# Attention and the w3 product in one block, pair 0's score parts in banks of their own

**Profile.** The page is one execution under the profiler, slowest core; times in us unless marked ns, Lnnn a source line. Parts: engine busy times, 40 slices in busy tenths (PEclk is TensorE's granted clock), DMA queues, the critical chain, the costliest instruction groups (busy, mean ns, idle before and its releaser), DMA issues.

```text
span 1043.0 us, 16716 instructions
## 1 busy us (share of the span) xinstructions
PE 1014.5 (97%) x5927; PEld 933.6 (90%) x5928; DVE 443.0 (42%) x935; ACT 368.3 (35%) x681; POOL 533.9 (51%) x424
## 2 busy tenths in 40 slices
PE   6999999898999999999999999999999999999996
PEld 5899999787989898989899998889898989899895
DVE  6788888674224233332425652222232223222221
ACT  5999988843212222222224413212121212111110
POOL 8689999530000202020202136968778887878752
PEclk9999999999999999999999999999999999999998
DMA  8787886292970101010301166262717163634303
GB/s 174 165 199 193 208 209 169 73 282 75 367 298 2 61 0 61 0 61 0 127 15 62 52 222 177 79 180 69 193 32 217 23 191 70 191 71 141 41 8 45
DMA packets 73682, 125.27 MB, mean 120 GB/s; under 512 B 13073, under 2 KB 30609, under 8 KB 73634
## 3 DMA queue, kind: packets, MB, share of 16 engines
q1 hardware_dynamic: 64594, 103.74, 33.8%
q0 software_dynamic: 8960, 20.61, 9.9%
q10 hardware_dynamic: 80, 0.29, 0.1%
HBM read 78.73 MB, written 36.67 MB: 111 GB/s over the span
## 4 chain that ended last, share of the span: by engine, by line
PE 74%; DVE 1%; ACT 0%; POOLq 0%; issue 0%; DVEq 0%
PE ps_turn L1639 13%; PE ps_x L1615 10%; PE ps_b L1615 10%; PE ps_a L1686 10%; PE ps_x L1704 9%; PE ps_b L1686 9%; PE ps_small L1639 8%; PE ps_a L1595 2%; PE ps_small L1587 1%; PE ps_turn L1577 1%; PE ps_small L1569 0%; POOLq L894 0%; PE ps_small L1570 0%; DVE y_tile L1380 0%; DVE w_raw L1545 0%
## 5 line engine op out<-in xcount | busy, mean ns | idle before, releaser
L1142 POOL DMA_INDIRECT expert_rows<-x_rows,slot_idx x36 | 41.7, 1158 | 307.6 <-DVE slot_idx L1515 298.5
L1199 POOL DMA_INDIRECT out<-y_tile,out_rows x40 | 63.3, 1581 | 76.1 <-DVE y_tile L1380 71.5
L1242 ACT CAST xT_high<-ps_a 128x512 fp32r<-128x512 f32 x40 | 23.3, 587 | 190.3 <-PE ps_a L1595 190.3
L1317 ACT COPY prod<-ps_a 128x384 f32<-128x384 f32 x48 | 23.0, 480 | 163.7 <-PE ps_b L1686 163.7
L1522 DVE TENSOR_TENSOR prod<-ps_b,prod 128x384 f32<-128x384 f32 x48 | 26.8, 557 | 125.5 <-ACT prod L1317 125.5
L1615 PE MATMUL ps_b<-xT_high,w_high 128*128 128x256 f32 (+3 forms) x256 | 77.5, 303 | 0.0
L1639 PE MATMUL ps_turn<-wo_high,hT_high 128*128 128x512 f32 x192 | 76.2, 397 | 1.2 <-DVE hT_low L1371 1.2
L1615 PE MATMUL ps_x<-xT_high,w_high 128*128 128x256 f32 (+3 forms) x256 | 76.9, 300 | 0.0
L1615 PE MATMUL ps_x<-xT_low,w_high 128*128 128x256 f32 (+3 forms) x256 | 76.8, 300 | 0.0
L1615 PE MATMUL ps_x<-xT_high,w_low 128*128 128x256 f32 (+3 forms) x256 | 76.8, 300 | 0.0
L1615 PE MATMUL ps_b<-xT_high,w_low 128*128 128x256 f32 (+3 forms) x256 | 76.8, 300 | 0.0
(11 more groups left out here) (271 smaller groups left out, 3011.7 us busy)
## 6 DMA issues: line engine op xcount, KB each, us to landing
spare<-e_w SPq DMA_DIRECT2D x16, 1024.0 KB, 5.3
w_raw<-e_w SPq DMA_DIRECT2D x16, 1024.0 KB, 8.8
expert_rows<-zeros SPq DMA_DIRECT2D x8, 1290.0 KB, 15.3
ex_rows<-expert_rows SPq DMA_DIRECT2D x40, 258.0 KB, 4.1
k_raw<-kT SPq DMA_DIRECT2D x31, 288.0 KB, 4.9
out<-zeros SPq DMA_DIRECT2D x11, 512.0 KB, 10.3
q_raw<-qT SPq DMA_DIRECT2D x16, 288.0 KB, 4.5
q_mix<-q_top SPq DMA_DIRECT2D x16, 288.0 KB, 3.8
```

What stands on the lines that cost most here:

```text
L1142: nc.gpsimd.indirect_dma_start(out=rows_dram, out_offset=bass.IndirectOffsetOnAxis(ap=slot_idx[:, k, t:t + 1], axis=0), in_=x_rows[:, t, : ...
L1199: nc.gpsimd.indirect_dma_start(out=out, out_offset=bass.IndirectOffsetOnAxis(ap=out_rows[:, j:j + 1], axis=0), in_=y_tile[j][:], in_offset ...
L1242: nc.scalar.copy(xT_high[:, :, j * P:(j + 1) * P], ps_xT[j % XS][:].rearrange("p (c t) -> p c t", t=P)).then_inc(xhigh, 1)
L1317: nc.scalar.copy(prod[f % 2][:], ps_a[f % 2][:, 0:G]).then_inc(a_copied, 1)
```

**Timings so far.**

- median of 3 runs: 1044.92 us
- profiled execution, its own time: 1045.19 us
- span of the profile: 1043.0 us
- PE (TensorE) busy: 1014.5 us (97%)
- DVE (VectorE) busy: 443.0 us (42%)
- ACT (ScalarE) busy: 368.3 us (35%)
- POOL (GpSimd) busy: 533.9 us (51%)
- TensorE in the chain that ended last: 74%
- attention, first to last value matmul: to 202.4 us
- w3 product: 205.6 to about 252 us

**Task.**

```python
# q, k, v: (4, 8, 576, 64); keys are seen up to the end of the query's block of 64
scores = q @ k.T / sqrt(64), masked; attn = exp(scores - max) / (sum + 1e-9); x = attn @ v
x = x.transpose(0, 2, 1, 3).reshape(2304, 512)
# w1, w2: (512, 1024), w3: (1024, 1024), w_out: (1024, 512)
x = ((x @ w1) * (x @ w2)) @ w3 @ w_out
# E = 8 experts, the top 2 of noisy_logits for each token, w1: (8, 512, 1024), w2: (8, 1024, 512)
noisy_logits = x @ w_gate + log1p(exp(x @ w_noise)) * noise
out[token] += weight * (relu(x[token] @ w1[e]) @ w2[e])
```

**Modification.** The function `attention` becomes `attention_and_fuse`: the w3 product's instructions follow in the same block, on the same queues, with its tiles at fixed places over attention tiles that are no longer in use (or over raw q and k, once those were read). In the last pair ScalarE makes the high part of the first half of the first w3 block, and of chunks 0 to 3 of w_out, between and after its exponentials; VectorE makes the low parts of chunks 0 to 2. The fused results go to the two shared banks. The last pairs' sums and inverses go through the SyncE queue, the products for them stay on GpSimd. For pair 0 the parts two1, three0 and three1 get banks 0, 1 and 2, and wait for no maximum. The k_again rows of pair 0 are cast by GpSimd and ScalarE, one half each. For pair 1 ScalarE makes the high k of k_again from k_raw, where a transfer took it from k_parts. The filler matmuls of the start change their number and place.

```diff
-            nc.gpsimd.tensor_copy(rows_of(0, 1), staged[1]).then_inc(first_rows, 1)
+            nc.gpsimd.tensor_copy(rows_of(0, 1)[:, 0:PADDED], staged[1][:, 0:PADDED]).then_inc(first_rows, 1)
...
+            act.wait_ge(rows_loaded[1], 32)
+            nc.scalar.copy(rows_of(0, 1)[:, PADDED:2 * PADDED], staged[1][:, PADDED:2 * PADDED]).then_inc(other_rows, 1)
             cast_k(0)
...
+        def part_scores(n, part):
+            i, h = {"two": 2, "three": 3}[part[:-1]], int(part[-1])
+            bank = SHARED + h if n or part == "two0" else SCORES.index(part) - SCORES.index("two1")
+            return i, h, work[:, bank, 0:(i + 1) * P]
...
                 nc.scalar.copy(k_parts[n % OPERANDS][:, :, 0:S], k_raw[n % 2][:]).then_inc(k_cast, 1)
+                if 0 < n < OWN_COPIES:
+                    nc.scalar.copy(k_again[n][0:D, :, 0:S], k_raw[n][0:D]).then_inc(first_k_again, 1)
...
-                each(copy_k, p + 2)
+                if p + 2 >= OWN_COPIES:
+                    each(copy_k, p + 2)
...
-                if part in ("two1", "three0", "three1", "four"):
+                if n and part in ("two1", "three0", "three1", "four"):
                     pe.wait_ge(max_found, at + {"two1": 1, "three0": 2, "three1": 3, "four": 5}[part])
+                elif part == "four":
+                    pe.wait_ge(max_found, 2)
...
-            IDLE = {"one": 2, "two1": 2, "three1": 2, "four": 4}
+            IDLE = {"three1": 1, "four": 6}
...
 # ScalarE, after the units of pair p
+                if p == PAIRS - 1:
+                    act.wait_ge(prefetched, 16 * sum(len(some) for some in prefetch))
+                    act.wait_ge(q_rested, 2 * PAIRS)
+                    act.wait_ge(k_rested, 2 * PAIRS)
+                    cut_w3["high"](0, 0, [0])
                 each(exps, p, "second0")
                 each(exps, p, "second1")
+                if p == PAIRS - 1:
+                    cut_out["high"](0)
                 each(exps, p, "late0")
                 each(copy_max, p + 1, 0)
+                if p == PAIRS - 1:
+                    cut_out["high"](1)
                 each(exps, p, "late1")
                 each(copy_max, p + 1, 1)
+                if p == PAIRS - 1:
+                    for c in (2, 3):
+                        cut_out["high"](c)
+            fuse_on["scalar"](act, range(4, FUSE_CHUNKS))
...
 # VectorE
+                if p == PAIRS - 1:
+                    invert(p - 1)
+                    cut_w3["low"](0, 0, [0])
                 each(low, p, "late0")
...
+                if p == PAIRS - 1:
+                    cut_out["low"](0)
                 each(low, p, "late1")
+                if p == PAIRS - 1:
+                    for c in (1, 2):
+                        cut_out["low"](c)
+            fuse_on["vector"](dve, range(3, FUSE_CHUNKS), lambda: invert(PAIRS - 1))
...
 # in on_vector, ahead of the loop
+        for c in left:
+            if c == half:
+                w3_cut_low(0, 0, [1])
+            out_cut_low(c)
+        invert_last()
+        w3_cut_low(0, 1)
```

More of the change, by code:

```diff
@@ L1 @@
+import functools
+import math
 from contextlib import ExitStack
@@ L15, with attention_and_fuse @@
 KEPT_AT, KEPT = 86016, 12288
+FUSE_AT, FUSE_END = KEPT_AT + KEPT, 152848
 SLOTS = 3
-def attention(nc, qT, kT, v, identity, rows_q, rows_k, xT, prefetch, prefetched, kept, done):
+def attention_and_fuse(nc, qT, kT, v, identity, rows_q, rows_k, xT, prefetch, prefetched, kept, done, fuse):
     PAIRS, D, _, S = qT.shape
@@ L31, in attention @@
     OPERANDS = 3
+    OWN_COPIES = 2
+    FUSE_CHUNKS = fuse.keywords["chunks"]
     UNITS = ("first", "early0", "early1", "second0", "second1", "late0", "late1")
@@ L62, in attention, with operand @@
         at_start = nc.sbuf_base
[L63 to L66, removed]
+        LAST = (PAIRS - 1) % OPERANDS
+        GONE = [u for u in range(OPERANDS) if u != LAST]
+        q_top, q_mix, k_again, k_parts = ([None] * OPERANDS for _ in range(4))
+        def operand(store, name, u, width):
+            store[u] = sb(f"{name}{u}", [P, 2, width], F32R)
+        operand(q_top, "q_top", LAST, S)
+        operand(k_again, "k_again", LAST, PADDED)
+        operand(k_parts, "k_parts", LAST, PADDED)
+        for u in (LAST, GONE[1]):
+            operand(q_mix, "q_mix", u, S)
         pT_high = sb("pT_high", [P, 2, COLUMNS], F32R)
@@ L69, in attention @@
         ident = sb("ident_a", [P, P])
[L70 to L74, removed]
         v_raw = sb("v_raw", [P, TILES, 2, D])
@@ L80, in attention @@
         tmp[1] = [sb(f"tmp_a{h}", [P, S])[:] for h in range(2)]
+        sb("gap_a", [P, (KEPT_AT - (nc.sbuf_base - at_start)) // 4])
+        assert nc.sbuf_base == at_start + KEPT_AT
+        sb("kept_a", [P, KEPT // 4])
+        q_raw = [sb(f"q_raw{u}", [P, 2, S]) for u in range(2)]
+        k_raw = [sb(f"k_raw{u}", [P, 2, S]) for u in range(2)]
+        for u in GONE:
+            operand(k_again, "k_again", u, PADDED)
+            operand(k_parts, "k_parts", u, PADDED)
+            operand(q_top, "q_top", u, S)
+        operand(q_mix, "q_mix", GONE[0], S)
+        assert nc.sbuf_base <= at_start + FUSE_END
         work = ctx.enter_context(nc.psum_tensor("work", [P, 5, 512], F32))
@@ L90, in attention @@
         first_rows = sem("first_rows")
+        other_rows = sem("other_rows")
         first_rows_q = sem("first_rows_q")
@@ L119, in attention @@
         values_done = sem("values_done")
+        fused = [work[:, SHARED + u] for u in range(2)]
+        cut_out, cut_w3, fuse_on = fuse(ctx, fused, values_done, len(UNITS) * PAIRS, out_taken, normalized, PAIRS)
         block = ctx.enter_context(nc.Block())
@@ L168, in load_next_k @@
                 sp.wait_ge(k_rested, 2 * (n - 1))
-                if n == 2:
-                    sp.wait_ge(first_k_again, 1)
+                if n < 2 + OWN_COPIES:
+                    sp.wait_ge(first_k_again, n - 1)
                 load_k(n, sp)
@@ L223, in _ @@
                 each(gather_sums, p - 1)
-                each(copy_k, p + 2)
+                if p + 2 >= OWN_COPIES:
+                    each(copy_k, p + 2)
                 each(spread_inverses, p - 2)
                 each(load_q, p + 3)
-                each(load_v, p + 2)
-                each(copy_q, p + 2)
+                for do in (copy_q, load_v) if p < 0 else (load_v, copy_q):
+                    each(do, p + 2)
                 if 0 <= p - 2 < len(prefetch):
@@ L231, in _, with settle, settle_last @@
                         sp.dma_start(dst, src).then_inc(prefetched, 16)
+            def settle(n):
+                if n == PAIRS - 1:
+                    gather_sums(n)
+                else:
+                    store_inverses(n)
+                    spread_inverses(n)
+            def settle_last():
+                store_inverses(PAIRS - 1)
+                spread_inverses(PAIRS - 1)
+            sp.wait_ge(q_rested, 2 * PAIRS)
+            sp.wait_ge(k_rested, 2 * PAIRS)
+            sp.wait_ge(turned_done, after(PAIRS - 2, "late1"))
+            fuse_on["sync"](sp, settle, settle_last)
         @block.gpsimd
@@ L293, in each @@
                     do(n)
-            for p in range(-2, PAIRS):
+            for p in range(-2, PAIRS + 2):
                 each(rest_q, p + 1)
@@ L327, in max_of @@
                 else:
-                    i, h = {"two": 2, "three": 3}[part[:-1]], int(part[-1])
-                    nc.vector.tensor_reduce(found(i, h), work[:, SHARED + h, 0:(i + 1) * P], AX.X, ALU.max, negate=True).then_inc(max_found, 1)
+                    i, h, read = part_scores(n, part)
+                    nc.vector.tensor_reduce(found(i, h), read, AX.X, ALU.max, negate=True).then_inc(max_found, 1)
             def take_out(n):
@@ L469, in scores @@
                         pe.wait_ge(first_rows, 1)
+                        pe.wait_ge(other_rows, 1)
                         pe.wait_ge(first_rows_q, 1)
@@ L489, in scores @@
                 else:
-                    i, h = {"two": 2, "three": 3}[part[:-1]], int(part[-1])
-                    mm = nc.tensor.matmul(work[:, SHARED + h, 0:(i + 1) * P], top[:, h, i * P:(i + 1) * P], again[:, h, 0:(i + 1) * P],
-                                          start=True, stop=True)
+                    i, h, out = part_scores(n, part)
+                    mm = nc.tensor.matmul(out, top[:, h, i * P:(i + 1) * P], again[:, h, 0:(i + 1) * P], start=True, stop=True)
                 mm.then_inc(scores_done, 1)
@@ L599, in _ @@
                 each(values, p, "late0")
+            fuse_on["tensor"](pe)
 def row_of_sums(tmp, n, h):
@@ L620, in spread_of, with fuse_output_weights @@
     return stored[n % 2, h * D:(h + 1) * D].rearrange("p j -> (p j)").unsqueeze(0).to_broadcast([D, D * SUMS])
-def fuse_output_weights(nc, w1, w2, w3T, parts, raw, prefetched, xT, kept, done, PAIRS):
+def fuse_output_weights(nc, ctx, fused, values_done, VALUES, out_taken, normalized, PAIRS, w1, w2, w3T, parts, raw, chunks):
     P = 128
```

(216 more changed lines are left out.)

112 lines of the change are left out of this document (4 added, 108 removed).

**After the run.** The edit hardly moved the run time (-0.34%).

| | before | changed |
|---|---|---|
| median, 20 runs each, side by side | 1045.21 us | 1042.33 us |
| lowest to highest | 1042.94 to 1049.74 us | 1039.37 to 1045.70 us |
| ratio to before | 1 | 0.9966, 95% interval 0.9954 to 0.9978 |
| span of the profile | 1043.0 us | 1043.9 us |
| PE busy | 1014.5 us | 1016.9 us |

By the ratio, which is formed over all the runs, the kernel became faster by 3.6 us (0.34% of 1045.2); the two medians are 2.9 us apart. That is about half of the 6.9 us forecast, and the time lies outside the forecast range.

A forecast was written before the change was run, and what follows sets the result against it. TensorE, busy over 97% of the span, was taken to bound the kernel. The join's 4.7 us and the start's 2.2 us summed to 6.9 us, so 1038.1 us; the prediction was 1038.0 us, range 1034.5 to 1041.5.

The forecast's parts named there:

- 4.7 us from the join: Between attention and the w3 product: up to 5.8 us go, some is paid back, net 4.7 us.
- 2.2 us from the start: Pair 0's turned scores about 1.4 us earlier, pair 1's first scores no longer waiting for the transfer; together about 2.2 us.
- what the join pays back inside the w3 product: VectorE's wait for the last sums ahead of the second w3 block may cost another 0.4 us.
- TensorE is full from 30 us on: After the start: the reason given why most of the start's about 2.2 us would be kept.
- The wait ahead of the w3 product: TensorE's 3.24 us between last value matmul and first w3 matmul, behind the block's end and first casts; to be removed.
- The half clock's 2.6 us: Clock 0.50 until about 211.5 us: some 15 matmuls about 0.43 us apart instead of 0.23, costing 2.6 us more.
- The last exponentials: In the last pair: three ScalarE casts of 0.55 to 0.6 us ahead of them make TensorE wait perhaps 0.7 us.
- Pair 0's turned scores: At the start: own banks and a split k_again cast let them start about 1.4 us earlier.
- The rival in which both gains go: Casts starve TensorE at the join, fewer fillers keep pair 0 at half clock: about 1046 us; no separate chance given.
- the shorter run of filler matmuls: At the start, in the rival: it keeps TensorE at half clock through pair 0, so the start's gain goes.

The follow-up runs named there:

- second profile: The changed kernel run once more with no edit, beside the others: 1041.58 us, ratio 0.9968 (0.9953 to 0.9983) to the kernel before.

**Why the prediction was wrong.**

The forecast was 1038.0 us, 6.9 us off, made of 4.7 us from the join and 2.2 us from the start. (1044.92 less 6.9 is 1038.0; the 1038.1 in its sum is a slip.) Measured were 3.6 us off (ratio 0.9966, 0.9954 to 0.9978). The direction was right and the size was not. Two steps failed: the start's gain was taken as kept, and what the join pays back inside the w3 product was put at 0.4 us. The start's 2.2 us and some 1.4 us of the join's 4.7 us are about what is missing.

**The main cause: the start's gain does not leave pair 0.** The step that failed is that most of the start's gain would be kept because TensorE is full from 30 us on. At 29 us it was not full: the kernel before already waited 0.97 us there. That wait ends a chain whose times the change does not move. GpSimd ends the low v of pair 0 at 21.4 us, only then is pair 1's v loaded, it lands near 24.5 us, ScalarE casts it, copies the third operand buffer's mask rows for 2.4 us and then makes pair 0's second exponentials, and VectorE's low part of them starts at 29.02 us before and at 28.64 us after. TensorE came to it 2 us earlier and waited 2.58 us. With those two copies alone moved ahead of the cast of v, where ScalarE stood idle for 2.50 us, the wait was 0.17 us and the kernel took 1039.24 us, ratio 0.9933 (0.9906 to 0.9959), which is 7.0 us off in place of 3.6 us. (This also removes the 0.97 us wait of the kernel before, so it gives more than the 2.2 us forecast for the start.) The two intervals overlap by a hair, but the traces agree with the order: at the turn of the last pair's maxima, ahead of the join, the changed kernel with a full clock in between stands where the kernel before does (188.57 us both), and with the copies moved it stands at 184.70 us.

**What the wait and the clock cost, by milestones.** TensorE transposes ("turns") the maxima of each pair, and these turns serve as milestones. From the turn of pair 1's maxima to that of pair 2's, the traces give, one execution each:

| kernel | us | wait at 29 us | clock in between |
|---|---|---|---|
| before | 27.95 to 41.34: 13.39 | 0.97 | 1.00 |
| changed, second profile | 26.07 to 41.05: 14.98 | 2.57 | 1.00 |
| changed, first profile | 25.96 to 42.78: 16.82 | 2.58 | 0.50 from about 28.5 to 35.3 us |
| changed, gap filled with 14 matmuls | 25.61 to 40.58: 14.97 | filled | 1.00 |
| changed, mask rows copied first | 25.63 to 38.21: 12.58 | 0.17 | 1.00 |

The changed kernel comes to pair 1's turn 1.9 to 2.0 us earlier, near the 2.2 us forecast. The longer wait takes 1.6 us of it (14.98 - 13.39), and where the clock falls behind the wait another 1.84 us go (16.82 - 14.98). Filling the gap with matmuls whose results nobody reads gives the same 14.97 us as a gap with the clock full, so idle time and clock are two prices, and the first is paid in both executions. The clock's price is read from the traces alone: the kernel with the gap filled measured 0.9958 (0.9943 to 0.9973), which overlaps the changed kernel's interval. "TensorE: Matmul & The Clock Gate" in the Trainium skill, Part 1, says that the monitor runs freely and is not reset by a kernel's start, so that the point of change varies. The two executions of the changed kernel show that it varies, with half clock from about 28.5 to 35.3 us in one and from about 10.5 to 17.4 us in the other; no run here shows the reason.

**The join gave 3.2 to 3.4 us, not 4.7.** With attention and the w3 product in one block and the start left as before, the kernel took 0.9969 (0.9953 to 0.9984) of the time before, and its w3 product ends 3.35 us earlier. The wait ahead of the w3 product went as forecast: the first w3 matmul starts 14.40 us after the last turn of maxima in place of 17.03 us, 2.6 us less. The half clock's 2.6 us were sized rightly too. At 0.227 us each, 192 w3 matmuls are 43.4 us from the first start to the last; before they took 46.10 us, and the 2.7 us more lie in the stretch at half clock; with the join alone the clock was full there. The term that was mis-sized is what is paid back in the w3 product, 0.4 us in the forecast for one wait for VectorE ahead of the second w3 block: with the join alone the matmuls took 45.38 us, 2.0 us over 43.4, and in the two profiles of the changed kernel 46.03 and 45.12 us, 2.6 and 1.7 us over. With the join alone TensorE waits three times, 0.27, 0.32 and 0.31 us, for low parts, and each wait costs about 0.55 us from start to start: in the changed kernel the matmuls about the first of them start 0.66 and 0.34 us apart where 0.23 is usual. The third of them is the one forecast, ahead of the second w3 block; the other two were not in the sum. Another 0.3 us goes on the first matmuls of the product.

**Why VectorE was late there: shown in part.** The forecast priced the casts put on ScalarE (0.55 to 0.6 us each) and, for VectorE, only a wait for the last sums. It left out VectorE's low parts of w_out and w3, which run beside GpSimd's normalization products. With the join alone, the low part of w_out that meets a GpSimd product takes 1.83 us, and the next one, with GpSimd idle, 0.68 us. One run moved the mask rows and also cut the last two pairs' products to 16 columns. Against the run with the mask rows moved alone, a group of four low parts fell from 3.70 to 2.48 us, one of two from 2.38 to 1.25 us, TensorE's waits in the w3 product from 2.0 to 0.6 us, and the product from 46.88 to 44.80 us. The total time did not follow (0.9943, 0.9925 to 0.9962, against 0.9933), so this is shown for the stage and not for the kernel. What it shows is the third wait, ahead of the second w3 block, which is gone. For the first two waits the cause is argued and not shown: ahead of them a low part again took 1.84 us, beside a product of the pair before, which that run left whole, and they stayed at 0.28 and 0.33 us. The changed kernel's own waits for VectorE in the w3 product come to 1.2 and 0.9 us in its two profiles, so with 0.6 us left at most about half of them goes with the last two pairs' products. "SBUF — State Buffer" in the Trainium skill, section "Who interferes with whom", says that a VectorE instruction with two inputs in SBUF contends with a GpSimd one that reads SBUF, and one with at most one such input, outside the 2-port modes, does not. The traces agree: the low part of w_out, both inputs in SBUF, took 1.83 us, while the attention's low part with one input in PSUM stayed at 0.69 us beside the same pair's GpSimd products.

**What held.** The last exponentials were held up as forecast: 0.56 us of wait against the 0.7 us assumed. Pair 0's turned scores start 1.42 us earlier (18.52 to 17.10 us), as forecast. The clock stayed full over the join. The rival in which both gains go did not come about as such, since the join's gain stayed; but the start's gain did go, by a wait and not by the shorter run of filler matmuls. Even with half clock from about 10.5 to 17.4 us pair 1's turn came 1.9 us earlier.

**What stays open.** The start edits alone measured 0.9980 (0.9965 to 0.9995), about 2 us off, while on top of the join they add nothing that can be measured (0.9966 and 0.9968 with them, 0.9969 without). The intervals do not exclude a gain under 1 us in both. Between pair 2's turn and the last pair's the traces drift apart by up to 0.9 us (the first profile of the changed kernel is 1.44 us behind the kernel before at the one and 2.29 us at the other), and nothing here explains that.

**What to carry to other kernels.**

Work made earlier at the head of a pipeline is worth only what the next chain lets through: follow the bounding engine past the change to its next short wait, and check whether what ends that wait moves too. A wait of 0.97 us in the profile of before was the sign that the 2 us of gain could be lost, and the cure was to reorder two copies into the idle time of the same engine, ahead of its wait for a load. When casts are moved under another stage, price them by what they take while the other engines do what they do at that time: a low part of 128x512 took 0.68 us with GpSimd idle and 1.83 us behind one of its products.

**What the runs showed that was not expected.**

- TensorE's clock fell without one long wait. With the start edits alone it went to 0.50 (1.2 GHz) at about 21.7 us, after waits of only 0.17, 0.56 and 0.57 us in the 5 us before, and stayed there until about 31.9 us; at half clock the 2.6 us wait was gone. With the join alone it was at 0.50 from about 22.7 to 26.1 us, and there too TensorE did not wait at 29 us.
- The wait at 29 us brought half clock in one execution of the changed kernel (2.58 us) and not in the other (2.57 us). At the start of the third block, behind the same wait of 2.80 us, the granted clock of 250 to 260 us was 0.83 before, 0.69 in the first profile of the changed kernel and 1.00 in the second.
- A wait of 0.3 us within a run of 128x512 matmuls costs about 0.55 us.
- Where VectorE's low parts (two inputs in SBUF) and GpSimd's products meet, either can be the one held up. With the join alone a low part that started 0.14 us after a product of 1.43 us took 1.83 us in place of 0.68. In the changed kernel a product started at 209.33 us, while VectorE was in the second of four low parts in a row; all four stayed at 0.68 us, and the product took 2.81 us, where the same product took 1.15 us in the kernel before.
